# Prologue, states-times-weights tiles, first result and second weights reordered in a two-stage split-precision kernel

### What does this kernel compute?

```python
scores = scale * np.matmul(x, state.transpose(0, 1, 3, 2))      # softmax over the states -> a
xread = np.matmul(a, state)
scores2 = scale * np.matmul(state, x.transpose(0, 1, 3, 2))     # softmax over the tokens -> a2
sread = np.matmul(a2, x)
attn = np.concatenate([xread, sread], axis=2)                   # to (4352, 512)
y1 = (attn @ w_a) * (attn @ w_b) @ w_out                        # 512 -> 1536 -> 512
h = y1 @ w_in                                                   # 512 -> 2048
out = (h - np.tanh(h)) @ w_out2                                 # 2048 -> 512
```

### What was edited?

The states of two batch entries are loaded with four transfers instead of eight, and x of the first block by head, issued from ScalarE, instead of in four transfers on SyncE's queue. The prologue is put in another order: tiles of states times weights between the parts of the attention, six of them instead of four before block 0, the placing of the state sums inside block 0, seven instead of six staged weight tiles split first. In a step of an even block both tiles are made after product a, and the output of the step before is made in one piece. y1 of a block is rounded and its low part made at step 0 of the next block instead of step 1. The low part of the second weights is made by VectorE instead of GpSimd, in steps 1, 3, 5, 7, 9 and 11 of the last block (six instead of five there) and with each step of stage two (`m + 6` instead of `m + 5`), and three of their loads go ahead of the last store of y1. The last 256 rows of the result are stored with two transfers, one on SyncE's and one on ScalarE's queue, instead of eight.

```diff
@@ -56,13 +56,15 @@
-    state_v = state.rearrange("b (u h) n d -> b h n u d", h=4)
+    x0_v = x[0, :, :, :].rearrange("h (q c) d -> h q c d", c=QC)
+    state_v = state.rearrange("(g b) (u h) n d -> g h n b u d", b=2, h=4)
     wa_v = w_a.rearrange("(k p) (c j) -> p k c j", p=P, j=2 * P)
...
     out_v = out.rearrange("(b t) n -> b t n", t=T)
+    out_tail_v = out.rearrange("(u b t) n -> u b t n", t=T, u=2)[:, :, S:T, :]
 
@@ -71,7 +73,7 @@
         bdt_high, bdt_low = sem("bdt_high"), sem("bdt_low")
-        x_loaded = sem("x_loaded")
+        x_loaded, x0_loaded = sem("x_loaded"), [sem(f"x0_loaded_{p}") for p in range(PAIRS)]
         xt_mm, xt_ready = sem("xt_mm"), sem("xt_ready")
@@ -187,14 +192,16 @@
 
-            g = blk // 2
+            g, n = blk // 2, blk * F1 + f
             made = []
-            if blk < B and blk % 2 == 0 and f < F1 - 2:
+            if blk < B and blk % 2 == 0 and f < F1 - 2 and n >= 1:
                 made = [("sw", g * TILES + 4 * (f // 2 + 1) + 2 * (f % 2) + u) for u in range(2)]
...
             own = []
+            if blk == 0 and f == 1:
+                own.append(("rt", 0))
             if i < B:
@@ -211,12 +218,13 @@
         holders = [("prep", 0)] + [("xt", p) for p in range(PAIRS)] + [("st", q) for q in range(QUADS)]
-        holders += [("sw", t) for t in range(4)] + [("a2t", 0), ("a2t", 1), ("sr", 0), ("rt", 0)]
+        holders += [("sw", 0), ("sw", 1), ("a2t", 0), ("a2t", 1), ("sw", 2), ("sw", 3), ("sr", 0)]
+        holders += [("sw", 4), ("sw", 5)]
         for blk in range(B + 1):
...
                 made, own = step_order(blk, f)
-                holders += [("a", n)] + made[0:1] + [("b", n)] + made[1:2] + own
+                holders += [("a", n)] + made + [("b", n)] + own
         holders += [("h", m) for m in range((B + 1) * F2)]
@@ -230,14 +238,12 @@
                     sp.wait_ge(prep_mm, g)
-                for b in range(2):
-                    for head in range(4):
-                        sp.dma_start(bd[head * NS:(head + 1) * NS, b, :, (head % 2) * D:(head % 2 + 1) * D],
-                                     state_v[2 * g + b, head, :, :, :]).then_inc(state_loaded, 16)
+                for head in range(4):
+                    sp.dma_start(bd[head * NS:(head + 1) * NS, :, :, (head % 2) * D:(head % 2 + 1) * D],
+                                 state_v[g, head, :, :, :, :]).then_inc(state_loaded, 16)
 
             def load_x(i):
-                if i > 0:
-                    sp.wait_ge(sr_mm, i)
+                sp.wait_ge(sr_mm, i)
                 for c in range(QC):
@@ -287,22 +293,22 @@
                 sp.wait_ge(y2_act, 2 * (blk + 1) if blk < B else 2 * B + 1)
-                sp.wait_ge(y2_dve, 2 * (blk + 1) if blk < B else 2 * B + 1)
+                if blk < B:
+                    sp.wait_ge(y2_dve, 2 * (blk + 1))
                 if blk < B:
...
                 else:
-                    for b in range(B):
-                        sp.dma_start(out_v[b, S:T, :],
-                                     y2[(b % 4) * NS:(b % 4 + 1) * NS, b // 4, :]).then_inc(y2_stored, 16)
+                    sp.dma_start(out_tail_v[0, :, :, :], y2[:, 0, :]).then_inc(y2_stored, 16)
 
...
             load_state(0)
-            load_x(0)
-            for j in range(6):
+
+            sp.wait_ge(x0_loaded[1], 32)
+            for j in range(7):
                 load_staged(j)
             load_x(1)
-            j = 6
+            j = 7
             for blk in range(B + 1):
@@ -328,11 +334,13 @@
                         load_w2(1)
-                    if blk == B and f >= 6 and f % 2 == 0:
-                        load_w2(f // 2 - 1)
+                    if blk == B and f >= 2 and f % 2 == 0 and f <= 6:
+                        load_w2(f // 2 + 1)
             assert j == len(staged)
+            for f in range(5, 8):
+                load_w2(f)
             store_y1(B)
-            for f in range(5, F2):
+            for f in range(8, F2):
                 load_w2(f)
@@ -340,7 +348,7 @@
                 store_y2(blk)
-            sp.wait_ge(y2_stored, 16 * B + 16 * B)
+            sp.wait_ge(y2_stored, 16 * B + 32)
 
@@ -378,7 +386,7 @@
             j = 0
-            while j < 6:
+            while j < 7:
                 split_staged(j)
@@ -390,21 +398,9 @@
 
-            def low_w2(f):
-                t, c = w2(f)
-                pool.wait_ge(v_high, f + 1)
-                pool.tensor_tensor(t[:, c, 1, :], v_stage[:, f % 2, :], plain(t[:, c, 0, :]),
-                                   ALU.subtract).then_inc(v_ready, 1)
-
-            f = 0
             while j < len(staged):
...
                 j += 1
-                if staged[j - 1][1] in (GROUPS * TILES + 15, GROUPS * TILES + 19):
-                    low_w2(f)
-                    f += 1
-            for f in range(f, F2):
-                low_w2(f)
 
@@ -441,7 +437,7 @@
                 ps = claim("prep", g)
-                pe.wait_ge(state_loaded, 128 * (g + 1))
+                pe.wait_ge(state_loaded, 64 * (g + 1))
                 for b in range(2):
@@ -450,7 +446,10 @@
                 ps = claim("xt", PAIRS * i + pair)
-                pe.wait_ge(x_loaded, 16 * QC * (i + 1))
+                if i == 0:
+                    pe.wait_ge(x0_loaded[pair], 32)
+                else:
+                    pe.wait_ge(x_loaded, 16 * QC * i)
                 for c in range(QC):
@@ -567,26 +566,25 @@
                 scores(0, quad)
-            for t in range(4):
+            for t in range(2):
                 state_weights(t)
...
             turn_a2(0, 1)
+            for t in range(2, 4):
+                state_weights(t)
             state_sums(0)
-            turn_sums(0)
+            for t in range(4, 6):
+                state_weights(t)
             for blk in range(B + 1):
...
                     hidden(blk, f, 0)
-                    for _, t in made[0:1]:
+                    for _, t in made:
                         state_weights(t)
...
                     if n > 0:
-                        output(n - 1, (0, 1))
-                    for _, t in made[1:2]:
-                        state_weights(t)
-                    if n > 0:
-                        output(n - 1, (2,))
+                        output(n - 1, (0, 1, 2))
                     for kind, v in own:
@@ -638,6 +636,8 @@
                 act.copy(bdt[:, :, :, :, :].rearrange("p b q s m -> p (b q s m)"), bank("prep", g)[:, :]).then_inc(bdt_ready, 1)
+
+            def round_states(g):
                 act.wait_ge(bdt_ready, g + 1)
@@ -732,6 +732,7 @@
                     copy_states(v)
+                    round_states(v)
                 elif kind == "xt":
@@ -740,28 +741,33 @@
 
+            for head in range(H):
+                act.dma_start(x_sb[:, :, head, :], x0_v[head, :, :, :]).then_inc(x0_loaded[head // 2], 16)
             copy_states(0)
...
                 copy_xt(0, pair)
+            round_states(0)
             for quad in range(QUADS):
                 exp_states(0, quad)
+            round_sw(0)
             exp_tokens(0)
-            for t in range(4):
+            round_sw(1)
+            copy_a2t(0)
+            for t in range(2, 4):
                 round_sw(t)
-            copy_a2t(0)
             round_at(0)
+            for t in range(4, 6):
+                round_sw(t)
             for blk in range(B + 1):
...
                     copy_a(n)
-                    for _, t in made[0:1]:
+                    for _, t in made:
                         round_sw(t)
-                    if f == 1 and blk > 0:
+                    round_ab(n)
+                    if f == 0 and blk > 0:
                         round_y1(blk - 1)
-                    round_ab(n)
-                    for _, t in made[1:2]:
-                        round_sw(t)
                     for kind, v in own:
@@ -770,8 +776,8 @@
                         round_tail()
-                    if blk == B and f >= 2 and f % 2 == 1:
-                        round_w2(f // 2 - 1)
+                    if blk == B and f in W2_STEPS:
+                        round_w2(W2_STEPS.index(f))
 
@@ -812,10 +818,12 @@
                     round_y1(B)
-                if m < F2 - 5:
-                    round_w2(m + 5)
+                if m < F2 - 6:
+                    round_w2(m + 6)
                 if m >= F2 + 1 and (m - 1) % F2 == 0:
                     copy_y2((m - 1) // F2 - 1)
+            act.wait_ge(y2_dve, 2 * B + 1)
+            act.dma_start(out_tail_v[1, :, :, :], y2[:, 1, :]).then_inc(y2_stored, 16)
 
@@ -901,6 +909,12 @@
                 dve.tensor_tensor(at[i % 2][:, 1, :], at_raw, plain(at[i % 2][:, 0, :]), ALU.subtract).then_inc(at_low, 1)
+
+            def low_w2(f):
+                t, c = w2(f)
+                dve.wait_ge(v_high, f + 1)
+                dve.tensor_tensor(t[:, c, 1, :], v_stage[:, f % 2, :], plain(t[:, c, 0, :]),
+                                  ALU.subtract).then_inc(v_ready, 1)
 
@@ -955,40 +969,43 @@
```

(54 more changed lines are left out.)

### What did one profiled run look like?

The page is one execution under the profiler, slowest core; times in us unless marked ns, Lnnn a source line. Parts: engine busy times, 40 slices in busy tenths (PEclk is TensorE's granted clock), DMA queues, the critical chain, the costliest instruction groups (busy, mean ns, idle before and its releaser), DMA issues.

```text
span 1567.4 us, 18577 instructions
## 1 busy us (share of the span) xinstructions
PE 1487.9 (95%) x6928; PEld 1202.3 (77%) x6928; DVE 891.3 (57%) x1371; ACT 634.0 (40%) x1159; POOL 327.5 (21%) x294
## 2 busy tenths in 40 slices
PE   4899999999999999999978999999999999999998
PEld 2677777777777777778867788888888888888887
DVE  4474456635574466632348765666566665666565
ACT  3443244433553244422234444434344343444443
POOL 3770055203450055230844200000000000000000
PEclk8899999999999999999989999999999999999999
DMA  3532033212322033050434020202002020201000
GB/s 78 138 101 81 11 94 116 60 58 61 121 62 81 1 106 109 27 171 12 158 111 134 14 81 1 81 1 81 1 7 75 1 81 1 81 0 55 0 28 14
DMA packets 88889, 97.67 MB, mean 62 GB/s; under 512 B 40928, under 2 KB 81888, under 8 KB 85728
## 3 DMA queue, kind: packets, MB, share of 16 engines
q1 hardware_dynamic: 88800, 96.49, 19.6%
HBM read 69.73 MB, written 26.74 MB: 62 GB/s over the span
## 4 chain that ended last, share of the span: by engine, by line
PE 73%; DVE 15%; ACT 4%; issue 4%; POOL 2%; DMA 1%; SPq 0%; DVEq 0%; ACTq 0%; POOLq 0%
PE bank L26 24%; PE bank L27 23%; PE bank L28 23%; DVE sw_even L921 3%; DVE sw_odd L921 2%; DVE gs L1012 2%; DVE abl L932 2%; DVE ab L927 1%; ACT abh L713 1%; PE bank L488 1%; DVE gs L1010 1%; DVE gs L1006 1%; ACT sw_even L695 1%; PE bank L455 1%; ACT h L782 1%
## 5 line engine op out<-in xcount | busy, mean ns | idle before, releaser
L798 ACT CAST gh<-gs 128x512 fp32r<-128x512 f32 (+1 forms) x144 | 86.0, 598 | 324.6 <-DVE gs L1012 324.6
L26 PE MATMUL bank<-abh,wo 128*128 128x512 f32 (+1 forms) x432 | 172.8, 400 | 7.4 <-DVE y L939 7.3
L27 PE MATMUL bank<-abl,wo 128*128 128x512 f32 (+1 forms) x432 | 165.6, 383 | 0.0
L28 PE MATMUL bank<-abh,wo 128*128 128x512 f32 (+1 forms) x432 | 165.5, 383 | 0.0
L927 DVE TENSOR_TENSOR ab<-ab,bank 128x512 f32<-128x512 f32 (+1 forms) x108 | 71.0, 658 | 151.4 <-PE bank L28 142.8
L996 DVE TENSOR_TENSOR gl<-gs,gh 128x512 fp32r<-128x512 f32 (+1 forms) x144 | 97.1, 674 | 98.5 <-ACT gh L798 98.3
L1003 DVE TENSOR_SCALAR mask<-gs 128x512 uint8<-128x512 f32 (+1 forms) x144 | 59.5, 413 | 158.7 <-ACT gs L785 158.7
L372 POOL TENSOR_TENSOR wt<-w_stage,wt 128x512 fp32r<-128x512 f32 x108 | 143.2, 1326 | 8.6
L706 ACT COPY ab<-bank 128x512 f32<-128x512 f32 (+1 forms) x108 | 60.7, 562 | 199.5 <-PE bank L28 195.2
L26 PE MATMUL bank<-w2b,gh 128*128 128x512 f32 x340 | 133.2, 392 | 5.4 <-DVE gl L996 5.4
L713 ACT CAST abh<-ab 128x512 fp32r<-128x512 f32 (+1 forms) x108 | 64.5, 597 | 178.4 <-DVE ab L927 178.4
(11 more groups left out here) (111 smaller groups left out, 3280.0 us busy)
## 6 DMA issues: line engine op xcount, KB each, us to landing
x<-y SPq DMA_DIRECT2D x8, 2048.0 KB, 7.4
xs<-x SPq DMA_DIRECT2D x8, 2048.0 KB, 9.3
w_stage<-in_moe_w_a_dram SPq DMA_DIRECT2D x120, 128.0 KB, 2.1
w_stage<-in_moe_w_b_dram SPq DMA_DIRECT2D x120, 128.0 KB, 2.3
x_sb<-in_x_dram SPq DMA_DIRECT2D x32, 256.0 KB, 4.5
out_dram<-y SPq DMA_DIRECT2D x8, 1024.0 KB, 4.8
v_stage<-in_moe_w_in_dram SPq DMA_DIRECT2D x16, 256.0 KB, 2.9
v_stage<-in_moe_w_out_dram SPq DMA_DIRECT2D x16, 256.0 KB, 3.2
```

The costliest lines, as they stand in the source:

```text
L26: pe.matmul(out, w_hi, m_hi, start=first, stop=False)
L27: pe.matmul(out, w_hi, m_lo, start=False, stop=False)
L28: return pe.matmul(out, w_lo, m_hi, start=False, stop=last)
L798: act.copy(gh[m % 3][:, 0:width], gs[m % 2][:, 0:width]).then_inc(g_high, 1)
```

### How fast was the old version?

| | |
|---|---|
| time, median of 3 runs | 1566.56 us (1566.0 to 1569.78) |
| profiled execution | 1569.24 us, span 1567.4 us |
| TensorE (PE) busy | 1487.9 us, 95% of the span |
| VectorE (DVE) busy | 891.3 us, 57% |
| ScalarE (ACT) busy | 634.0 us, 40% |
| GpSimd (POOL) busy | 327.5 us, 21% |
| TensorE busy from 0 to 50 us | 24.11 us |
| TensorE busy from 800 to 840 us | 29.81 us |
| TensorE busy from 1000 to 1520 us | 520.00 us |

### What was predicted before the run?

The prediction took TensorE, busy 95% of the span, as the bound, with only idle time and half-clock stretches to win. Savings of 10 + 11 + 15 + 7 + 1 + 3 = 47 us gave 1520 us, range 1508 to 1536.

### Did it help?

Change in run time: -3.7%.

| | before | changed |
|---|---|---|
| time, median | 1567.96 us (4 runs, 1566.0 to 1569.78) | 1509.06 us (4 runs, 1507.44 to 1511.73) |
| span of the profiled execution | 1567.4 us | 1505.6 us |
| TensorE busy | 1487.9 us, 95% | 1469.9 us, 98% |
| GpSimd busy | 327.5 us | 274.0 us |

The ratio is 0.9626, with a 95% interval of 0.9606 to 0.9646: 3.7% faster. The same products were made in both (6928 matmul instructions), and yet TensorE is busy 18 us less, because fewer of them ran at the half clock and fewer were restarted after a wait.

A forecast was written before the change was run, and what follows sets the result against it.

The forecast's parts named there:

- The faster direction: Whole kernel: the changed kernel is faster, chance 0.96, against 0.02 within 0.3% and 0.02 slower.
- The likeliest case: Whole kernel: 47 us off in sum, predicted as 1520 us.
- Tile order: Steady state: both states-times-weights tiles made ahead of the second product end 20 TensorE waits, 18.3 us; 15 us off.
- Rounding y one step earlier: Steady state: TensorE's waits for the low part of y, 7.3 us, go; 7 us off.
- Low part of the second weights on VectorE: Stage two: of 15.9 us of waits for gl, 9.6 counted at the change of stages; 1 us off the rest.
- Handoff: Between the stages: three loads ahead of y's last store end ScalarE's 9.71 us wait and TensorE's idling; 11 us off.
- Prologue: Before and in block 0: earlier x loads 5 us, shorter VectorE chain 4, two tiles made ahead 1.5; together 10 us.
- Last stores: Tail: eight stores issued in 3.63 us become one on each of two queues; 3 us off.
- The strongest way to the other side: VectorE late by 0.5 us in each of 108 steps, 54 us, giving 1574 us; slower had chance 0.02.

### Why was the prediction right in direction and size, and where its terms were off?

The main cause: TensorE sets the time, and the change takes away its waits on VectorE. In stage one the kernel before waited, from 51 us on, 20 times for the low part of a states-times-weights tile, 18.3 us, and 8 times for the low part of y (the stage's result), 7.3 us; the changed kernel has neither inside the blocks, and the first eight blocks of the stage are 33.5 of the 61.8 us by which the span fell. With the second tile of each step put back to its old place alone, the kernel took 1528.05 instead of 1509.06 us, with 18.9 us of those waits back.

- **The faster direction and the range** (1508 to 1536 us) held: 1509.06 us, a gain of 58.9 us. The likeliest case, 1520 us, was 11 us too high, since three terms were sized too small, and two too favourably. That the range held is partly luck: errors of opposite sign stood against each other, and the terms overlap.
- **Tile order (both tiles of a step made ahead of its second product), forecast 15 us: measured 19.0 us** when undone alone, with y's rounding kept early. The forecast counted only the idle time. Each wait costs about 0.3 us more for the restart: a step of stage two with a wait of 0.78 us took 6.51 us, one without took 5.44. And some waits of about 2 us were followed by 3.4 us at half clock. Blocks 2 and 6 of the kernel before, which had such a stretch, became 7.2 us shorter, block 4, which had none, 5.6 us; a stretch thus costs about 1.6 us. Against it stand four new waits, 5.6 us, from the new order of the banks.
- **Rounding y one step earlier, forecast 7 us: measured 18.9 us** when undone alone. That is more than the 7.3 us of waits it removed, as the terms are not independent. With two tiles split ahead of it the wait for y grows from 1.5 to 2.3 us in even blocks; its waits came to 9.5 us, and each brings its restart. And the store of y1, which was taken as free, stands ahead of loads of weight tiles in the same queue: with it late, the last block of stage one took 58.7 instead of 54.3 us. That the store is the whole cause of this is argued from the trace, not shown: the same block took up to 56.8 us in a kernel that does not delay it. The four parts undone one by one (this one, the tile order, the second weights and the loads) add up to 65.7 us, more than the whole gain.
- **Low part of the second weights on VectorE, forecast 1 us: measured 17.3 us.** This was the term most wrongly sized. The forecast saw 15.9 us of TensorE's waits for gl, the low part of stage two's activation, set 9.6 aside for the handoff, and took the remaining 6.3 us as staying. They did not stay: seven of these eight waits came behind one VectorE addition that took 2.7 instead of 0.69 us beside GpSimd's 128x1024 subtraction (2.4 to 2.8 us), the eighth behind a VectorE copy held up in the same way. The rows with the cause were in the trace of the kernel before:

```profile
849.19 2.82 POOL L396 TENSOR_TENSOR w2b<-v_stage,w2b 128x1024 fp32r<-128x1024 f32 x1 [3.69 <-ACT w2b L730]
849.83 2.73 DVE L1012 TENSOR_TENSOR gs<-gs,h 128x512 f32<-128x512 f32 x1
```

GpSimd, with nothing but tiles to split, is also no longer late in the last block of stage one, which the forecast did not count at all: 4.4 us of waits before (below), none in the changed kernel's trace, and 6.8 us with the subtractions on GpSimd again, four of them between that block's tiles where there had been two.

```profile
PE bank L26 <- POOL sw_even L372: 3.2, 3, 1.5
PE bank L26 <- POOL wt L372: 1.2, 1, 1.2
```
- **Handoff (three loads of second weights ahead of the last store of y), forecast 11 us: right.** The first output product of stage two came 9.4 us earlier relative to the first h, and some 2 us of half clock behind it went. With two of the three loads put back alone the kernel took 10.5 us more, and ScalarE waited 9.71 us for its weights again.
- **Prologue, forecast 10 us (5 for the loads, 4 for the chain, 1.5 for two tiles made ahead, which is 10.5): 6.0 us** to the first product, by the two timelines; no run undid this part alone. The early loads gave 4.2 of the 5 us. The reordered chain gave 1.8 of 4: GpSimd normalises the attention behind seven tile splits, two of which wait for products of tiles, and started that at 29.20 us, where it had started at 29.25. VectorE had the reciprocals for it ready at 23.9 instead of 29.2 us, and that lead was lost there. What the two tiles saved inside block 0 cannot be told apart: the block became 7.4 us shorter, with waits and a stretch at half clock gone as well.
- **Last stores (two transfers instead of eight), forecast 3 us faster: 3.6 us slower.** The forecast counted the issues, 3.63 us for eight, and forgot how a transfer is spread over the DMA engines. With eight stores again the end of the kernel took 6.1 instead of 9.7 us; with two on one queue 10.0 us. While they ran, the DMA engines were busy 56% with eight stores of 32 rows and 26% with two stores over four batch entries. The Trainium skill, "DMA: Bandwidth & Descriptors", section "Why a DMA increments its semaphore by 16 and not by 1", says that a transfer uses the largest number of engines, up to 16, that divides the slowest dimension of both its sides. By that rule, as an estimate, a destination of four batch entries of 32 rows gets 4 of 16 engines, and one of 32 rows gets 16; the measured share of 26% agrees with the first, and the 56% shows only that more than four worked.
- **The strongest way to the other side** was VectorE coming late by 0.5 us per step. It did come late, but only at one step in each even block, four waits of 1.2 to 1.9 us.

What stays open: how much of block 0 depends on where the clock falls. Traces of five kernels that are alike up to the end of block 0 end it 1.3 to 3.5 us later than the changed kernel's; four of them with a stretch at half clock there and one without. The last block of stage one varies too: 54.3 us in the changed kernel, 54.5 with both last stores on one queue and 56.8 with eight, though the three are alike up to its end. And the four undone parts are each measured with the other three in place, so none of them is a share of the gain.

### What carries over to other kernels?

Where TensorE is the bound, price a wait as its idle time, plus a restart (here 0.3 us), plus the chance of a stretch at the half clock (here 1.6 us); and give every split of a product a whole other product as slack, as both tiles ahead of product b do. Ask of a slow instance of an instruction what runs beside it before taking it as fixed: moving one subtraction from GpSimd to VectorE added VectorE work and still saved 17 us. A store in the same queue ahead of loads belongs to the loads' path. And fewer, larger transfers need not be faster: here two stores with an outer dimension of four took 3.6 us longer than eight of 32 rows.

### What did the runs show of the hardware?

- A VectorE addition of 128x512 in float32 took 2.73 us instead of 0.69 when a GpSimd subtraction of 2.83 us had started 0.65 us before it. The Trainium skill, "SBUF — State Buffer", section "SBUF: two separate sides", says that a VectorE instruction with two inputs in SBUF and a GpSimd instruction that reads SBUF share a port pair, which the one that starts first holds to its end while the other is blocked; the trace agrees, as VectorE's instruction ended 0.55 us after GpSimd's.
- Inside the blocks of stage one, 12 of 20 waits of TensorE of 1.85 to 3.04 us, over all eight traces, were followed by 3.4 us at 1.2 instead of 2.4 GHz, though TensorE had begun to work again 0.1 to 1.4 us before the clock fell. With y rounded late, one of three waits of 2.3 us in even blocks was. None of the shorter waits was.
- A store of 256 KB over four batch entries took 4.4 us from its first to its last 2 KB packet, and two of them 7.0 us, on one queue or on two; the same 512 KB in eight stores took 3.6 us.
